# Gate logits of a linear attention kernel summed over head pairs by TensorE, without the identity products

**Profile.** The page is one execution under the profiler, slowest core; times in us unless marked ns, Lnnn a source line. Parts: engine busy times, 40 slices in busy tenths (PEclk is TensorE's granted clock), DMA queues, the critical chain, the costliest instruction groups (busy, mean ns, idle before and its releaser), DMA issues.

```text
span 879.4 us, 15628 instructions
## 1 busy us (share of the span) xinstructions
PE 808.9 (92%) x5680; PEld 782.7 (89%) x5680; DVE 517.8 (59%) x1088; ACT 450.0 (51%) x810; POOL 96.1 (11%) x115
## 2 busy tenths in 40 slices
PE   5999999655669999999999999999999999999995
PEld 4887878555559999999999999999999999999994
DVE  6999999678732662564266256426625633661662
ACT  2454555344552872494287259428625832862542
POOL 1211112000030012010100201110020110001001
PEclk9999999777769999999999999999999999999998
DMA  8987878940046271433317134341713534170000
GB/s 212 260 224 194 214 208 289 200 99 0 0 102 170 72 144 54 144 74 81 128 60 143 54 143 80 81 139 41 143 54 143 93 77 156 22 135 28 1 1 27
DMA packets 27798, 98.64 MB, mean 112 GB/s; under 512 B 4400, under 2 KB 7472, under 8 KB 25840
## 3 DMA queue, kind: packets, MB, share of 16 engines
q0 software_dynamic: 8480, 40.90, 22.1%
q1 hardware_dynamic: 12656, 46.75, 17.0%
q10 hardware_dynamic: 6624, 10.49, 4.7%
HBM read 88.68 MB, written 9.44 MB: 112 GB/s over the span
## 4 chain that ended last, share of the span: by engine, by line
PE 77%; DVE 16%; issue 4%; POOL 1%; DMA 1%; DVEq 1%; ACT 0%; SPq 0%; ACTq 0%; POOLq 0%
PE ps L1244 23%; PE ps L1245 23%; PE ps L1246 23%; DVE after L842 2%; DVE kt L857 2%; DVE junk L972 1%; DVE b L848 1%; DVE at L882 1%; PE ps L1194 1%; DVE qt L856 1%; PE ps L1144 1%; PE ps L1184 1%; PE ps L1116 1%; PE ps L1239 1%; PE ps L1110 1%
## 5 line engine op out<-in xcount | busy, mean ns | idle before, releaser
L1244 PE MATMUL ps<-m_hi,w_hi 128*128 128x384 f32 x384 | 130.8, 341 | 0.2 <-DVE m_lo L1065 0.2
L1246 PE MATMUL ps<-w_hi,h_lo 128*128 128x384 f32 x384 | 129.7, 338 | 0.0
L1245 PE MATMUL ps<-w_lo,h_hi 128*128 128x384 f32 x384 | 129.3, 337 | 0.0
L1245 PE MATMUL ps<-m_lo,w_hi 128*128 128x384 f32 x384 | 129.1, 336 | 0.0
L1246 PE MATMUL ps<-m_hi,w_lo 128*128 128x384 f32 x384 | 129.0, 336 | 0.0
L1244 PE MATMUL ps<-w_hi,h_hi 128*128 128x384 f32 x384 | 128.8, 336 | 0.0
L1052 DVE SCALAR_TENSOR_TENSOR h_lo<-ps,h_hi 128x384 fp32r<-128x384 f32 x64 | 35.7, 558 | 153.7 <-ACT h_hi L723 153.7
L723 ACT ACTIVATE h_hi<-ps 128x384 fp32r<-128x384 f32 x64 | 31.5, 492 | 147.3 <-PE ps L1246 147.3
L1072 DVE TENSOR_TENSOR h_lo<-turn,h_hi 128x384 fp32r<-128x384 f32 x128 | 71.0, 554 | 57.6 <-ACT h_hi L746 57.6
L756 ACT ACTIVATE turn<-ps,quarter 128x384 f32<-128x384 f32 x128 | 73.8, 577 | 46.2 <-PE ps L1246 46.1
L750 ACT ACTIVATE turn<-turn 128x384 f32<-128x384 f32 x128 | 67.6, 528 | 42.5 <-DVE turn L1082 42.5
(11 more groups left out here) (193 smaller groups left out, 1550.1 us busy)
## 6 DMA issues: line engine op xcount, KB each, us to landing
w_lo<-in_w_dram POOLq DMA_DIRECT2D x16, 1536.0 KB, 11.1
w_raw<-in_w_dram SPq DMA_DIRECT2D x14, 1536.0 KB, 6.4
zqk<-in_zqk_dram SPq DMA_DIRECT2D x42, 192.0 KB, 3.6
w_raw<-in_wfirst_dram SPq DMA_DIRECT2D x24, 256.0 KB, 3.9
w_lo<-in_wfirst_dram POOLq DMA_DIRECT2D x2, 3072.0 KB, 18.4
vin<-in_vpad_dram ACTq DMA_DIRECT2D x22, 256.0 KB, 4.0
x_rows<-y ACTq DMA_DIRECT2D x24, 192.0 KB, 3.4
zqk<-in_zqk_dram SPq DMA_DIRECT2D x42, 96.0 KB, 3.6
```

The lines of the kernel that those rows point to most:

```text
L1244: nc.tensor.matmul(out, w[0], x[0], start=first, stop=False)
L1245: nc.tensor.matmul(out, w[0], x[1], start=False, stop=False)
L1246: return nc.tensor.matmul(out, w[1], x[0], start=False, stop=last)
```

**Old kernel.**

| what | us |
|---|---|
| time, median of three runs | 881.41 (881.19 to 881.93) |
| the profiled execution's time | 881.14 |
| its span | 879.4 |
| TensorE / VectorE / ScalarE / GpSimd busy, whole span | 808.9 / 517.8 / 450.0 / 96.1 |
| from 93 to 125 us (attention): TensorE busy, of 32.0 | 29.76, granted clock 1.00 |
| the same stretch: VectorE busy, of 32.0 | 30.90 |
| from 150 to 175 us (end of attention, routing): TensorE busy, of 25.0 | 16.64, granted clock 0.83 |
| from 200 to 263 us (routing): TensorE busy, of 63.0 | 38.65, granted clock 0.73 |

**Task.**

```python
def _attn_ref(q, k, v, f_logit):            # B=4, H=8, S=768, D=48
    f = 1.0 / (1.0 + np.exp(-f_logit))
    state = np.zeros((B, H, D, D))
    for t in range(S):
        state = f[:, :, t, :, None] * state + einsum('bhd,bhe->bhde', k[:, :, t], v[:, :, t])
        y[:, :, t] = einsum('bhd,bhde->bhe', q[:, :, t], state)

def _moe_ref(x, w_gate, w1, w2):            # N=3072, D=384, E=8, F=1024
    cap = N // E
    logits = x @ w_gate
    order = argsort(-logits.flatten())      # greedy: a token to an expert, cap tokens each
    ...
    out[mask] = np.maximum(x[mask] @ w1[e], 0.0) @ w2[e]

def _moe2_ref(x, w_in, w_out):              # d_ff = 2048
    h = x @ w_in
    return (h * np.cos(h)) @ w_out
```

**Modification.** Each head pair's product gives only the 96 columns of y. Four further products a chunk, one for each pair, add the 8 logits of a chunk in the accumulator, in a column block of its own, so that the six chunks of a batch lie side by side. VectorE copies the logits of a batch at once. TensorE's wait ahead of `turn_y` goes by the copy of y, and at a batch's first chunk by the copied logits. The four products of the identity ahead of `outputs` are left out.

```diff
--- before.py
+++ after.py
@@ -39,7 +39,6 @@
     PARTS = P // (B * H)
     DE = D // PARTS
     PER_STEP = 5
-    FILL = 4
 
 
     LEVELS = P // E
@@ -219,7 +218,8 @@
         px = ps[:, 7, :]
         seed = ps[:, 0:2, :].rearrange("p a n -> p (a n)")[:, 0:NP * (C + 1)].rearrange("p (j t) -> p j t", t=C + 1)
         pu = ps[:, 2, 0:NP * D].rearrange("p (j d) -> p j d", d=D)
-        yl = px[:, 0:NP * (2 * D + E)].rearrange("p (j n) -> p j n", n=2 * D + E)
+        yl = px[:, 0:DM].rearrange("p (j n) -> p j n", n=2 * D)
+        pl = px[:, DM:DM + NC * E]
 
         vt = [ps[:, 0:3, :].rearrange("p a n -> p (a n)"), ps[:, 3:6, :].rearrange("p a n -> p (a n)")]
         small = ps[:, 6, :]
@@ -620,7 +620,7 @@
                 act.wait_ge(y_turned, n + 1)
                 if not isinstance(n, int) or n >= 2:
                     act.wait_ge(y_stored[c % 2], bi * (8 * NC) + 16 * (c // 2))
-                nc.scalar.copy(y[:, c % 2, :].rearrange("p (j n) -> p j n", j=NP), yl[:, :, 0:2 * D]).then_inc(y_copied, 1)
+                nc.scalar.copy(y[:, c % 2, :].rearrange("p (j n) -> p j n", j=NP), yl).then_inc(y_copied, 1)
                 act.wait_ge(y_copied, n + 1)
                 act.dma_start(x_dram[bass.ds(n * P, P), :], y[:, c % 2, :]).then_inc(y_stored[c % 2], 16)
 
@@ -856,10 +856,10 @@
                 nc.vector.tensor_tensor(qt[:, c % 2, :, :], zqk[:, c % SLOTS, 1], b[:, :, 1:C + 1], ALU.mult).then_inc(qt_done, 1)
                 nc.vector.tensor_tensor(kt[:, c % 2, :, :], zqk[:, c % SLOTS, 2], after[:, :, 1:C + 1], ALU.mult).then_inc(kt_done, 1)
 
-            def lcopy(n):
-
-                dve.wait_ge(y_copied, n + 1)
-                nc.vector.tensor_reduce(L[:, bass.ds(n, 1), :].rearrange("p o e -> p (o e)"), yl[:, :, 2 * D:2 * D + E].rearrange("p j e -> p e j"), AX.X, ALU.add).then_inc(l_copied, 1)
+            def lcopy(bi):
+
+                dve.wait_ge(y_copied, NC * bi + NC)
+                nc.vector.tensor_copy(L[:, bass.ds(bi * NC, NC), :].rearrange("p c e -> p (c e)"), pl).then_inc(l_copied, 1)
 
             dve.wait_ge(scans_ready, 3)
             decays(0, 0, True)
@@ -893,8 +893,8 @@
                         i.then_inc(state_done, 1)
                         dve.wait_ge(state_done, bi * (NC - 1) + c + 1)
                         nc.vector.tensor_tensor(sdec[:, 1 - s], state[:], total[:, c + 1, :, None].to_broadcast([P, NP, D]), ALU.mult).then_inc(sdec_done, 1)
-                    if not first or c >= 1:
-                        lcopy(n - 1)
+                    if not first and c == 0:
+                        lcopy(bi - 1)
                     if last and c == NC - 1:
 
                         dve.wait_ge(lowest_done, B + 1)
@@ -908,11 +908,11 @@
             batches(dve, body)
             dve.wait_ge(sound_set, 1)
             ok = dve.value_load(sound[0:1, 0:1], min_val=0, max_val=1)
-            lcopy(NT - 1)
-            dve.wait_ge(l_copied, NT)
+            lcopy(B - 1)
+            dve.wait_ge(l_copied, B)
             redo_dve(dve, ok)
 
-            dve.wait_ge(l_copied, NT)
+            dve.wait_ge(l_copied, B)
             dve.wait_ge(y_done, NT)
 
             then(nc.vector.tensor_reduce(hi[:, 0:1], flat(L), AX.X, ALU.max))
@@ -1092,22 +1092,23 @@
 
             pe.wait_ge(const_ready, 1)
 
-            def turn_y(n):
+            def turn_y(n, c, bi):
 
                 if isinstance(n, int) and n == 0:
                     pe.wait_ge(wg_loaded, 32)
                 pe.wait_ge(yT_copied, n + 1)
                 if not isinstance(n, int) or n >= 1:
-                    pe.wait_ge(l_copied, n)
+                    pe.wait_ge(y_copied, n)
+                if c == 0 and not (isinstance(n, int) and n == 0):
+                    pe.wait_ge(l_copied, bi)
                 for j in range(NP):
-                    i = nc.tensor.matmul(yl[:, j, :], yT[:, j, :], back[:, j, :], start=True, stop=True)
+                    nc.tensor.matmul(yl[:, j, :], yT[:, j, :], back[:, j, 0:2 * D], start=True, stop=True)
+                for j in range(NP):
+                    i = nc.tensor.matmul(pl[:, c * E:(c + 1) * E], yT[:, j, :], back[:, j, 2 * D:2 * D + E], start=(j == 0), stop=(j == NP - 1))
                 i.then_inc(y_turned, 1)
 
-            def outputs(n, c, keep_busy):
-
-                if keep_busy:
-                    for i in range(FILL):
-                        nc.tensor.matmul(pt[:, 0:P], ident[:], ident[:], start=True, stop=True)
+            def outputs(n, c):
+
                 pe.wait_ge(at_done, 2 * n + 2)
                 if not isinstance(n, int) or n >= 1:
                     pe.wait_ge(yT_copied, n)
@@ -1133,7 +1134,7 @@
                         if c == 0:
 
                             pe.wait_ge(v_loaded[(NC - 1) % SLOTS], bi * (16 * NC // SLOTS))
-                        outputs(n - 1, (c - 1) % NC, True)
+                        outputs(n - 1, (c - 1) % NC)
 
                     pe.wait_ge(kt_done, n + 1)
                     if older:
@@ -1150,7 +1151,7 @@
                             i = nc.tensor.transpose(pt[:, j * P:(j + 1) * P], kt[:, c % 2, j, :], ident[:])
                         i.then_inc(ks_turned, 1)
                     if older:
-                        turn_y(n - 1)
+                        turn_y(n - 1, (c - 1) % NC, bi)
                     if c < NC - 1:
                         pe.wait_ge(ks_done, bi * (NC - 1) + c + 1)
                     if c < NC - 1:
@@ -1167,8 +1168,8 @@
                     nc.tensor.transpose(pt[0:1, 0:P], least[:, 0:1], ident[:]).then_inc(least_turned, 1)
                     pe.wait_ge(v_loaded[(NC - 1) % SLOTS], B * (16 * NC // SLOTS))
                     pe.wait_ge(sdec_done, B * (NC - 1))
-                    outputs(n, NC - 1, False)
-                    turn_y(n)
+                    outputs(n, NC - 1)
+                    turn_y(n, NC - 1, bi)
             batches(pe, body)
```

**Outcome.** Run time went up by 1.2%.

The changed kernel takes 891.88 us (median of four runs, 886.39 to 897.02) against 881.3 us before: a ratio of 1.012, 95% interval 1.0079 to 1.0161. It is 10.6 us slower where 878.1 us was forecast, and its runs lie further apart than those of before (880.54 to 881.93). The profiled execution took 891.92 us, its span is 890.2 us.

What follows compares the result with a forecast made beforehand. VectorE was taken to set the pace in attention, about 6.55 us a chunk. From 881.4 us, 2.2 for the reduction came off, 0.8 for later f was added, 1.9 for faster kt came off: 878.1 us, range 874.3 to 881.2.

Steps and rivals of the forecast that it cites:

- booked their removal as free: TensorE in attention: 1.16 us of identity products a chunk go, from time that was idle otherwise.
- The failed step: TensorE in attention: identity products, 1.16 us a chunk, removed from otherwise idle time, with no term in the sum.
- The sum, 881.4 - 2.2 + 0.8 - 1.9: Time before, less VectorE's reduction, plus later f at batch starts, less faster kt products: 878.1 us.
- the strongest way to end slower: TensorE without identity products loses full clock; 5.3 us of work outgrows VectorE's 6.55; six chunks, some 4 us each: about 905.
- all slower ends: Whole kernel: chance 0.13 of ending slower, against 0.60 faster and 0.27 within 0.2%.
- The narrow passes: TensorE, before the copy of y: eight passes a chunk, estimated at 0.5 us, making f 0.5 us later.
- The smaller gains: Attention: some 2.2 us from VectorE's dropped reduction and 1.9 us from kt products no longer slowed by f.
- a later gate f would fall behind the product that makes kt: Attention: f 0.5 us later falls behind kt's start, winning 0.25 to 0.4 us a chunk; about a third counted.
- the 16 that were counted on: Chunks where f might fall behind kt's start: up to 5 us over 16, about a third of that counted.
- The reduction of the logits left 20 of 24 chunks: VectorE in attention: one 0.18 us reduction goes in 20 of 24 chunks, returning 0.09 to 0.14 us each, some 2.2 us.
- 0.4 us later than reckoned: Gate f in attention: reckoned 0.5 us later; at batch starts that may cost 0.2 us, four times, about 0.8 us.
- the 3.3 us that the sum came to: Whole kernel: net gain from 881.4 to 878.1 us, by the terms - 2.2 + 0.8 - 1.9.

**Why the prediction was wrong, and where it was right.**

**The main cause: without the identity products TensorE loses its full clock in attention.** Those four products a chunk ran in time in which TensorE only waited for VectorE, and the prediction booked their removal as free. They were not work, but they kept the clock at its upper level. The changed kernel's trace shows four falls from 1.00 to 0.50, two at the first and two at the third chunk of a batch, where TensorE stood idle for 0.89 to 1.33 us just before. Between the starts of the scans the intervals that hold the falls are 8.05, 10.21, 7.45, 11.07 and 7.12 us, where the same ones before were 6.17, 6.56, 6.56, 6.30 and 6.40: 11.9 us more together. The kernel as a whole is 10.6 us slower. Two runs show that this is the cause and not company. The kernel before without its identity products, with nothing else changed, takes 888.8 us, 8.0 us more, and its clock falls at the first and third chunks of batches likewise. And the changed kernel with identity products put back only ahead of the outputs made at the first and third chunk of each batch shows a clock of 1.00 from 20 to 160 us and takes 882.2 us, 1.2 us more than the kernel before beside it, so all but 1.2 of the 10.6 us come back.

In the Trainium skill, "TensorE: Matmul & The Clock Gate", section "A second HAM failure mode: psum-queue depth-cycling" tells of a kernel in which brief idle spells between groups of matmuls, coming often, make the clock swing between its two levels. The trace agrees: the levels are 0.50 and 1.00, and idle spells of 0.9 to 1.3 us stand before the four falls here, and of 2.1 us before those at 48 and 61 us in the kernel before without its identity products.

**The failed step: the identity products were taken out at no cost.** The sum, 881.4 - 2.2 + 0.8 - 1.9, took them from time that was idle otherwise and has no term for the clock. What was put at nothing measured 8.0 us where the identity products alone were left out, and 11.9 us in the five intervals of the changed kernel. The mechanism itself had been seen: the prediction named the lost clock as the strongest way to end slower, but gave all slower ends only 0.13 together. Its price for that way was 4 us in each of six chunks, 905 us; measured are 0.7 to 4.8 us in five intervals, about half of that in all. What spoke for the chance stood in the profile: the kernel runs products of the identity, whose result nobody reads, just where TensorE would have been idle, and in the routing, where TensorE is busy 38.65 of 63.0 us, the clock was 0.73.

**The narrow passes were undersized.** The logit sums on TensorE, eight passes of 8 columns a chunk, were put at 0.5 us by carrying the slope from 104 and 128 columns downwards. They take 0.91 us, from their start to the next product's, while the eight passes of 96 columns ahead of them take 0.87. The weight loads say why: eight of them take 0.97 us beside 8 columns and 0.97 us beside 96, so that a pass this narrow takes as long as its load. With the identity products put back in all chunks of the changed kernel, TensorE is busy without a gap, a mid-batch chunk takes 7.09 us from scores to scores, and the kernel 892.6 us at full clock: what TensorE then does is too much for VectorE's 6.55 us. Against identity products at the first and third chunk alone, the four further places cost 10.4 us. Whether the third chunk needs them is less clear: with them at the first chunk alone the median was 881.4 us, in eight of eleven runs at most 882.0, but 889.9 in the run whose trace shows two falls at third chunks.

**The smaller gains came, and were mostly given back.** That a later gate f would fall behind the product that makes kt, and leave it fast, was right: from 20 to 170 us that product takes 0.72 us on average in the changed kernel, 0.90 us before (20 to 150 us). It took 1.09 or 1.10 us in 11 of 24 chunks before, not in the 16 that were counted on, and in 3 after. The reduction of the logits left 20 of 24 chunks as said. But f, 0.4 us later than reckoned, now also comes late for VectorE's scan, which reads it: over six chunks that ran at full clock but for the first half microsecond (from 104.5 us of the changed kernel) the scan waited for it twice at the start, 0.76 and 0.51 us. The six took 37.60 us from scan to scan, the same six before 37.96. So at full clock the change is worth some 0.4 us in six chunks, 1.4 us in the 24 (an estimate from these), not the 3.3 us that the sum came to. The kernel with identity products at the first and third chunks shows about as much: from its fifth scan to the last pair of masking products it takes 126.3 us, the kernel before 127.5. That it is nevertheless 1.2 us over before, and not under it, is only partly explained. In its profiled run (883.6 us) TensorE ran at half speed for longer at the start of the program, though the column of the granted clock shows 1.00 there: the products of 96 columns at 21.4 us still took 1.58 us where 1.03 is usual, and the fifth scan began at 33.23 us, 2.7 us later than before. Another 1.1 us were lost between attention and the experts. Five of its ten runs took 879.9 to 881.2 us and five 883.3 to 886.0; whether the start separates the two groups stays open, since only a run of the slower group has a trace.

**What to carry to other kernels.**

Before dummy products on TensorE are taken out, or TensorE's work is moved, look at what keeps it busy in the longest idle spells and ask what the clock would do there; the busy share does not show it, since slow products count as busy. Read the granted clock in short stretches beside the time, and if a filler is needed, try it only where the idle spells are: in two of six chunks it held the clock in the trace taken, in all six, beside the new passes, it made TensorE the bottleneck. A sum moved to TensorE as a matmul of few columns cost its weight load here: eight passes took about as long with 8 columns as with 96.

**What the runs showed of the hardware that was not expected.**

The length of a single idle spell does not tell whether the clock falls: before, TensorE was idle for 1.38 us ahead of the outputs at 85.70 us, right after identity products, and stayed at 1.00; in the changed kernel it fell after 1.33 us at 91 us and after 0.89 us at 47 us, and yet it stayed at 1.00 there too after 1.30 us at 134 us, ahead of the outputs at the first chunk of the last batch. The kernel before, then the changed kernel:

```profile
85.70 1.09 PE L1116 MATMUL ps<-at,vin 128*64 128x128 f32 x16 [1.38 <-DVE at L882]
```
```profile
134.12 1.09 PE L1117 MATMUL ps<-at,vin 128*64 128x128 f32 x16 [1.30 <-DVE at L882]
```

And the fall is not the same in each run: the kernel with identity products at first chunks alone took 879.6 us in one run and 889.9 us in another, with a mean granted clock of 0.963 and 0.947. What exactly decides it was not tried.
